# Order of the start-up work in a linear attention and two-layer expert kernel: a weight tile cast and split earlier, a last low part ahead of a piece's, k scaled ahead of two products

## The chip, the cores and the metric

The kernel runs on one core of one Trainium2 chip. The metric is the device time of one execution in microseconds (us); lower is better. Besides its time, one execution was recorded instruction by instruction by the hardware profiler. A core has five engines that run their own instruction streams and wait for each other through semaphores: TensorE (PE, matmuls), VectorE (DVE), ScalarE (ACT), GpSimd (POOL) and SyncE (SP, which here only issues DMAs). ScalarE issues DMAs as well.

## The reference, cut to what matters

```python
# r, k, v: (batch 4, heads 8, seq 768, dim 48); w, u: (heads, dim)
for t in range(S):
    cur = einsum('bhd,bhe->bhde', u * k_t, v_t)
    y_t = einsum('bhd,bhde->bhe', r_t, state + cur)
    state = w[:, :, None] * state + einsum('bhd,bhe->bhde', k_t, v_t)
x = y as (3072 tokens, 384)
x = ((x @ w1) * (x @ w2)) @ w3 @ w_out          # 384 -> 1024 -> 1024 -> 384
h = x @ w_in                                     # 384 -> 2048
out = (h * cos(h)) @ moe2_w_out                  # 2048 -> 384
```

All arrays are float32.

## The kernel before

**Matmuls in three passes.** Each operand of a large product is split into a high part (a cast to fp32r, `_h`) and a low part (the float32 value minus that, `_l`), and TensorE adds high x high, high x low and low x high. ScalarE casts the high parts, VectorE (GpSimd for a few) subtracts to get the low parts.

**Stages.** First the product w3 @ w_out (called w34, 1024 x 384) is made once, in eight row tiles f = 0..7 (`w34_whole` for 0 and 1, in plain float32; three passes for 2 to 7, in the loop of L1303). A tile f needs its w3 tile in SBUF, its high part (`w3t_high(f)`, ScalarE, L693), its low part (`w3t_low(f)`, VectorE, L951), and the low part of an earlier w34 tile (`w34_low(f-2)`, L956), which frees the PSUM bank. w3 tiles come in three buffers, loaded by `start_w3(f)` (a 512 KB DMA from ScalarE's queue); from tile 5 on such a load waits until the low part of tile f-3 was made. Then x (the attention's result) goes through w1 and w2 (`up_a`, `up_b`), a gate (`gate`, `high`, `low`) and w34 (`down`), in eight steps of eight slots. The second layer follows for the rest of the run.

**Attention.** The sequence is cut into 24 chunks of 128 tokens. Chunk n needs k and r scaled by powers of w, by dimension (`scale_k_dims`, `scale_r_dims`, VectorE, L873) and by token (`scale_k`, GpSimd, L442). The current token's own term is the sum over dimensions of k*u*r: `times_u` and `times_r` on GpSimd (L449, L456), `sum_kur` on VectorE (L895, makes z), then `diagonal` writes z on the diagonal of the scores (eight ScalarE instructions for chunks 0 to 2, L705, one GpSimd instruction later, L464). `take_sums` on VectorE (L914, L917) makes the two new states, each from a state that GpSimd has decayed (`decay_first`, `decay_second`), and masks the scores. TensorE does a chunk in a `burst(m, n)`: scores and sums of chunk m, outputs of chunk n. Bursts stand between other matmuls: burst(1, 0), burst(2, 1) and burst(None, 2) inside w34 tiles 3, 4 and 5, burst(3, None), (4, 3), (5, 4), (6, 5) in slots 0, 1, 3, 4 of the first step, and so on. Before a burst TensorE waits for the scaled k and r, v, the masked scores and the states. y is copied, stored to DRAM and loaded back as x.

**What sets the order.** The order on each engine is written out by hand: a list of calls for each engine ahead of the steps, and inside the steps dictionaries from a slot to a chunk (`scaled_at`, `raw_at`, `k_at`, `z_at`). An engine takes its list strictly in order. SyncE's list loads k, r (`load_krT`, `load_kr`) and v (`load_v`) of a chunk when its buffer is free; `load_v(2)` waits until burst(1, 0) is through.

w1, w2 and w_out come in pieces of 384 KB: `start_piece(i)` loads, `piece(i)` on ScalarE casts, `piece(i)` on VectorE subtracts. Pieces 4, 6, 8, 10 are w1 and 5, 7, 9, 11 are w2; piece 7 (the second of w2) is first needed in slot 1 of step 0. `start_piece(11)` waits for the low part of piece 7.

The profile leaves numbers out of names: `w_raw` is w3_raw, `w_l` is w34_l, w1_l or w2_l (by its line), `w_h` likewise.

Of the kernel before, what the change touches and what calls it, by code (L numbers as in the profile page):

```python
# [49 lines left out]
def build(nc, r, k, v, w, u, moe_w1, moe_w2, moe_w3t, moe_w_out, moe2_w_in, moe2_w_out,  # L50
# [11 lines left out]
    NF = FF // P  # L62
# [265 lines left out]
    for j in range(1, NSTEP - 1):  # L328
        for i in range(HC):
            n = HC * (j + 1) + i  # L330
            bursts[NF * j + 2 * i] = (n + 1 if n + 1 < NCH else None, n)
    scaled_at, raw_at, k_at, z_at = {2: 5, 3: 6, 5: 7}, {1: 5, 3: 6, 5: 7}, {2: 5, 3: 6, 6: 7}, {3: 5, 4: 6, 6: 7}
    for slot, (n, _) in bursts.items():
        if slot >= NF and n is not None and n + 1 < NCH:
            k_at[slot], raw_at[slot + 1], scaled_at[slot + 1], z_at[slot + 2] = n + 1, n + 1, n + 1, n + 1
# [100 lines left out]
    def _(pool):  # L436
        def scale_k(n):
            pool.wait_ge(s_kr[n % 2], 32 * (n // 2 + 1))
            if n >= 2:
                pool.wait_ge(s_x[0], 2 * (n - 1))  # L440
                pool.wait_ge(s_x[1], 2 * (n - 1))
            nc.gpsimd.tensor_tensor(k_sc[:, n % 2, :, 0:D], k_raw[:, n % 2, :, :], k_table[:, :, :],  # L442
                                    ALU.mult).then_inc(s_ksc, 1)

        def times_u(n):
            pool.wait_ge(s_kr[n % 2], 32 * (n // 2 + 1))
            if n >= 1:
                pool.wait_ge(s_kur, n)
            nc.gpsimd.tensor_tensor(ku[:, :, :], k_raw[:, n % 2, :, :], u_table[:, :, :],  # L449
                                    ALU.mult).then_inc(s_ku, 1)  # L450
# [8 lines left out]
        def diagonal(n):  # L459

            pool.wait_ge(s_z, n + 1)
            if n >= 2:
                pool.wait_ge(s_y, 2 * (n - 1))
            nc.gpsimd.tensor_tensor(  # L464
                scores[:, n % 2, :, :], ident_sub[:, :].unsqueeze(1).broadcast_to([P, H, SUB]),
                z[:, n % 2, :, :].broadcast_to([P, H, SUB]), ALU.mult).then_inc(s_diag, 1)
# [9 lines left out]
        def decay_first(n):  # L476
            if n % CH == 0:
                nc.gpsimd.memset(decayed0[:, :, :], 0.0).then_inc(s_dec0, 1)
            else:
                pool.wait_ge(s_S0, n + 1)  # L480
                nc.gpsimd.tensor_tensor(decayed0[:, :, :], state0[:, n % 2, :, 0:D],
                                        decay[:, :, :].broadcast_to([P, HP, D]), ALU.mult).then_inc(s_dec0, 1)
# [118 lines left out]
        decay_first(3)  # L601
        scale_k(3)
        diagonal(3)
        times_u(4)
        times_r(4)
        scale_k(4)
        diagonal(4)
        low(0)
        for slot in range(NF * NSTEP):
            if slot in z_at:  # L610
                diagonal(z_at[slot])
            if slot + 1 < NF * NSTEP:
                low(slot + 1)
            n, _ = bursts.get(slot, (None, None))
            if n is not None and n + 1 < NCH:
                decay_second(n)
                decay_first(n + 1)
            if slot in raw_at:
                times_u(raw_at[slot])
                times_r(raw_at[slot])  # L620
            if slot in k_at:
                scale_k(k_at[slot])

        def low2(n, par):

# [9 lines left out]
    def _(act):  # L635
# [46 lines left out]
        def start_w3(ft):  # L682
            if ft >= WHOLE + 3:
                act.wait_ge(s_wtl, ft - WHOLE - 2)
            elif ft >= 3:
                act.wait_ge(s_w34, ft - 2)
            act.dma_start(w3_raw[:, ft % 3, :, :], moe_w3t[ft]).then_inc(s_w3[ft % 3], 16)

        def w3t_high(ft):
            act.wait_ge(s_w3[ft % 3], 16 * (ft // 3 + 1))  # L690
            if ft >= WHOLE + 2:
                act.wait_ge(s_w34, ft - 1)
            nc.scalar.copy(w3t_h[:, ft % 2, :, :], w3_raw[:, ft % 3, :, :]).then_inc(s_wth, 1)  # L693
# [31 lines left out]
        w3t_high(2)  # L725
        w34_high(1)
        start_w3(4)
        act.wait_ge(s_halves, 4)
        diagonal(0)
        start_w3(5)  # L730
        w3t_high(3)
        start_piece(4)
        start_piece(5)
        w34_high(2)
# [128 lines left out]
    def _(dve):  # L863
# [27 lines left out]
        def sum_kur(n):  # L891
            dve.wait_ge(s_kur, n + 1)
            if n >= 2:
                dve.wait_ge(*diagonal_done(n - 2))
            nc.vector.tensor_reduce(z[:, n % 2, :, 0], kur[:, :, :], axis=AX.X, op=ALU.add).then_inc(s_z, 1)  # L895
# [47 lines left out]
        def piece(i):  # L943
            dve.wait_ge(s_sth, i + 1)
            _, high_part, low_part = piece_a(i)
            nc.vector.tensor_tensor(low_part, staged(A_SLOTS, i, low_part), high_part.bitcast(F32),
                                    ALU.subtract).then_inc(s_stl, 1)

        def w3t_low(ft):
            dve.wait_ge(s_wth, ft - WHOLE + 1)  # L950
            nc.vector.tensor_tensor(w3t_l[:, ft % 2, :, :], w3_raw[:, ft % 3, :, :],  # L951
                                    w3t_h[:, ft % 2, :, :].bitcast(F32), ALU.subtract).then_inc(s_wtl, 1)

        def w34_low(ft):
            dve.wait_ge(s_w34h, ft + 1)
            nc.vector.tensor_tensor(w34_l[:, ft, :], p_acc[ft % 2][:, 0:DM], w34_h[:, ft, :].bitcast(F32),  # L956
                                    ALU.subtract).then_inc(s_w34l, 1)
# [35 lines left out]
        w34_low(0)  # L993
        scale_r_dims(0)
        w3t_low(2)
        sum_kur(0)
        w34_low(1)
        take_sums(0)
        scale_k_dims(1)
        scale_r_dims(1)  # L1000
        w3t_low(3)
        w34_low(2)
        sum_kur(1)
        scale_k_dims(2)
# [18 lines left out]
        piece(6)  # L1023
        x_low(0, 0, 2)
        w34_low(6)
        piece(7)
        scale_k_dims(4)
        scale_r_dims(4)
        sum_kur(4)
        w34_low(7)  # L1030
        gate(0, 0)

        def y2_low(g, gg, t):
            dve.wait_ge(s_yh, KT * g + t + 1)
# [87 lines left out]
    def _(pe):  # L1122
# [105 lines left out]

        def down(n, f, j):
            pe.wait_ge(s_gl, n + 1)  # L1230
            if f == 0:
                pe.wait_ge(s_y2, j + 1)
            for t in range(KT):
                cols = slice(t * P, (t + 1) * P)
                ins = split_product(p_acc[t][:, 0:HT], lambda q: w34_h[:, q, cols], lambda q: w34_l[:, q, cols],
                                    lambda q: g1_h[:, q % 2, :], lambda q: g1_l[:, q % 2, :], [(f, f)],
                                    first=f == 0, last=f == NF - 1)
            if f == NF - 1:
                ins.then_inc(s_acc, 1)
# [63 lines left out]
        for f in range(WHOLE, NF):  # L1303
            pe.wait_ge(s_wtl, f - WHOLE + 1)
            pe.wait_ge(s_w34l, f - 1)
            for t in range(NF):
                w34_highs(f, t)
                w34_low_high(f, t)
                ins = w34_high_low(f, t)
                if (f, t) == (3, 1):  # L1310
                    burst(1, 0)
                elif (f, t) == (4, 2):
                    burst(2, 1)
                elif (f, t) == (5, 0):
                    burst(None, 2)
            ins.then_inc(s_w34, 1)
# [1 line left out]
        pe.wait_ge(s_xl, HC)  # L1318
        up_a(0, 0, 0)
        up_b(0, 0, 0)  # L1320
        pe.wait_ge(s_w34l, NF)


        for j in range(NSTEP):
# [93 lines left out]
```

## Time and profile before

| what | value |
|---|---|
| time, median of 3 runs | 811.67 us (810.39 to 812.17) |
| profiled execution, its own time | 812.03 us |
| profiled execution, span from first to last instruction | 810.5 us |
| TensorE busy | 800.0 us, 99% of the span |
| VectorE, ScalarE, GpSimd busy | 407.6, 380.7, 352.7 us |
| mean granted TensorE clock | 0.997 of full |
| chain that ended last, share of TensorE | 95% |
| TensorE busy in the first 100 us | 93.57 us |

The profiled execution took 1.5 us more than its span: what lies ahead of the first and behind the last instruction. TensorE's busy share is near 100% in nearly all of the 40 slices of the page, so only the few stretches in which it is idle, or runs at a lower clock, can be gained without taking matmuls away. They are in the first 100 us.

### The profile page before, as it was taken

To read this page: it belongs to the slowest core of one execution; us is meant where nothing else is said; L and a number is where in the kernel's file an instruction comes from. 1 tells how busy PE (TensorE), PEld (TensorE's weight loads), DVE (VectorE), ACT (ScalarE), POOL (GpSimd) and SP (SyncE) were. 2 spreads that over 40 slices of the span, in tenths; PEclk is the share of its full clock that TensorE was granted. 3 is DMA by queue.
4 is the path that set the end of the run, shared out by engine and by line. 5 is a ranking of instruction groups with operands and counts; after the bars stand their busy time and mean duration, and the time that the engine had idled before them with its cause. 6 is when DMAs were issued, how large, how long until landed. Compare 5 with 4: busy or idle time off the path is not lost.

```text
span 810.5 us, 16368 instructions
## 1 busy us (share of the span) xinstructions
PE 800.0 (99%) x6718; PEld 716.5 (88%) x6718; DVE 407.6 (50%) x649; ACT 380.7 (47%) x663; POOL 352.7 (44%) x312
## 2 busy tenths in 40 slices
PE   9899999999999999999999999999999999999998
PEld 6799999999999999999998888888888888888886
DVE  6684634333434434322359755554555555554653
ACT  4543222222222222222458667665665665766664
POOL 4644646455565546431214444333432432533432
PEclk9999999999999999999999999999999999999999
DMA  9883434252342523212322001001001001000001
GB/s 316 262 234 90 135 97 135 70 144 79 110 127 81 154 72 111 80 31 78 96 81 79 0 1 40 0 1 40 1 0 40 1 0 40 1 0 26 15 0 40
DMA packets 79054, 58.95 MB, mean 73 GB/s; under 512 B 23297, under 2 KB 72578, under 8 KB 78978
## 3 DMA queue, kind: packets, MB, share of 16 engines
q1 hardware_dynamic: 63554, 46.61, 19.4%
q10 hardware_dynamic: 15424, 11.28, 4.5%
q8 instruction: 53, 0.87, 0.5%
q14 instruction: 23, 0.19, 0.1%
HBM read 48.43 MB, written 9.44 MB: 71 GB/s over the span
## 4 chain that ended last, share of the span: by engine, by line
PE 95%; DMA 1%; DVE 1%; POOL 0%; ACTq 0%; ACT 0%; issue 0%; SPq 0%; POOLq 0%; DVEq 0%
PE p_h L1130 24%; PE p_acc L1130 13%; PE p_a L1130 12%; PE p_b L1130 12%; PE p_out L1346 8%; PE p_out L1345 8%; PE p_out L1349 8%; PE p_y L1149 3%; PE p_x L1144 2%; PE p_x L1140 2%; PE p_y L1155 1%; PE p_acc L1270 1%; DMA r_raw<-in_r_tokens 1%; PE p_acc L1276 1%; PE p_acc L1273 1%; DMA stage_a<-in_moe_w_out 1%
## 5 line engine op out<-in xcount | busy, mean ns | idle before, releaser
L627 POOL TENSOR_TENSOR g_l<-g,g_h 128x512 fp32r<-128x512 f32 x96 | 149.9, 1562 | 240.9 <-ACT g_h L810 240.9
L493 POOL TENSOR_TENSOR g_l<-g,g_h 128x384 fp32r<-128x384 f32 x64 | 72.5, 1133 | 157.4 <-ACT g_h L661 157.4
L1079 DVE TENSOR_TENSOR g<-angle,p_h 128x512 f32<-128x512 f32 x96 | 65.8, 686 | 109.1 <-ACT angle L819 109.1
L1130 PE MATMUL p_h<-y_h,wi_h 128*128 128x512 f32 x288 | 112.1, 389 | 0.0
L1130 PE MATMUL p_h<-y_l,wi_h 128*128 128x512 f32 x288 | 112.1, 389 | 0.0
L1345 PE MATMUL p_out<-g_h,wq_l 128*128 128x512 f32 x288 | 112.0, 389 | 0.0
L1346 PE MATMUL p_out<-g_h,wq_h 128*128 128x512 f32 x288 | 112.0, 389 | 0.0
L1130 PE MATMUL p_h<-y_h,wi_l 128*128 128x512 f32 x288 | 112.0, 389 | 0.0
L810 ACT CAST g_h<-g 128x512 fp32r<-128x512 f32 x96 | 59.7, 622 | 66.9 <-PE p_out L1349 42.2
L661 ACT CAST g_h<-g 128x384 fp32r<-128x384 f32 x64 | 32.9, 515 | 115.0 <-DVE g L935 115.0
L815 ACT ACTIVATE angle<-angle 128x512 f32<-128x512 f32 x96 | 60.6, 632 | 49.7 <-DVE angle L1089 49.7
L935 DVE TENSOR_TENSOR g<-a_sb,p_b 128x384 f32<-128x384 f32 x64 | 35.2, 550 | 93.8 <-PE p_b L1130 93.8
L1349 PE MATMUL p_out<-g_l,wq_h 128*128 128x512 f32 x288 | 80.9, 389 | 0.0
L657 ACT COPY a_sb<-p_a 128x384 f32<-128x384 f32 x64 | 30.8, 482 | 94.9 <-PE p_a L1130 86.9
L1089 DVE SCALAR_TENSOR_TENSOR angle<-turns,angle 128x512 f32<-128x512 int32 x96 | 71.3, 743 | 3.3
L819 ACT ACTIVATE angle<-angle,half_pi 128x512 f32<-128x512 f32 x96 | 69.5, 724 | 3.1
L1086 DVE SCALAR_TENSOR_TENSOR angle<-turns,p_h 128x512 f32<-128x512 int32 x96 | 65.4, 682 | 3.0 <-ACT turns L803 3.0
L1130 PE MATMUL p_acc<-g_h,w_l 128*128 128x384 f32 x192 | 66.7, 347 | 0.0
L1130 PE MATMUL p_a<-x_h,w_l 128*128 128x384 f32 x192 | 64.2, 335 | 0.8 <-DVE w_l L956 0.8
L1130 PE MATMUL p_acc<-g_l,w_h 128*128 128x384 f32 x192 | 64.4, 336 | 0.0
L1130 PE MATMUL p_acc<-g_h,w_h 128*128 128x384 f32 x192 | 64.4, 335 | 0.0
L1130 PE MATMUL p_b<-x_h,w_h 128*128 128x384 f32 x192 | 64.2, 334 | 0.0
(110 smaller groups left out, 1716.4 us busy)
## 6 DMA issues: line engine op xcount, KB each, us to landing
kT_raw<-in_k_dims SPq DMA_DIRECT2D x24, 256.0 KB, 3.2
rT_raw<-in_r_dims SPq DMA_DIRECT2D x24, 256.0 KB, 4.5
v_raw<-in_v_tokens SPq DMA_DIRECT2D x24, 256.0 KB, 2.8
k_raw<-in_k_tokens SPq DMA_DIRECT2D x24, 192.0 KB, 3.7
r_raw<-in_r_tokens SPq DMA_DIRECT2D x24, 192.0 KB, 4.4
x_raw<-y_transposed SPq DMA_DIRECT2D x24, 192.0 KB, 2.7
out<-out_sb SPq DMA_DIRECT2D x18, 256.0 KB, 2.2
w_raw<-in_moe_w3t ACTq DMA_DIRECT2D x8, 512.0 KB, 6.6
```

Of the source, the lines that this page charges most:

```text
L493: nc.gpsimd.tensor_tensor(g1_l[:, n % 2, :], g1[:, n % 2, :], g1_h[:, n % 2, :].bitcast(F32), ALU.subtract).then_inc(s_gl, 1)
L627: nc.gpsimd.tensor_tensor(g2_l[:, par, :], g2[:, par, :], g2_h[:, par, :].bitcast(F32), ALU.subtract).then_inc(s_g2l, 1)
L810: nc.scalar.copy(g2_h[:, n % 2, :], g2[:, n % 2, :]).then_inc(s_g2h, 1)
L815: nc.scalar.activation(angle[:, n % 2, :], angle[:, n % 2, :], ACT.Abs).then_inc(s_ang, 1)
L819: nc.scalar.activation(angle[:, n % 2, :], angle[:, n % 2, :], ACT.Sin, bias=half_pi[:, :], scale=-1.0).then_inc(s_sin, 1)
L1079: nc.vector.tensor_tensor(g2[:, n % 2, :], angle[:, n % 2, :], p_h[n % 4][:, :], ALU.mult).then_inc(s_g2, 1)
L1086: nc.vector.scalar_tensor_tensor(out=angle[:, n % 2, :], in0=turns[:, n % 2, :], scalar=-TWO_PI_HI, in1=p_h[n % 4][:, :], op0=ALU.mult, op ...
L1089: nc.vector.scalar_tensor_tensor(out=angle[:, n % 2, :], in0=turns[:, n % 2, :], scalar=-TWO_PI_LO, in1=angle[:, n % 2, :], op0=ALU.mult, ...
L1130: ins = mm(dst, lhs(x), rhs(y), start=first and q == 0 and p == 0, stop=last and q == len(tiles) - 1 and p == 2)
L1345: mm(bank[t][:, :], wq_l[:, f, cols], g2_h[:, f % 2, :], start=f == 0, stop=False)
L1346: mm(bank[t][:, :], wq_h[:, f, cols], g2_h[:, f % 2, :], start=False, stop=False)
L1349: ins = mm(bank[t][:, :], wq_h[:, f, t * P:(t + 1) * P], g2_l[:, f % 2, :], start=False, stop=f == NF2 - 1)
```

## The change

Four reorderings, with no operation added or taken away.

1. ScalarE: `start_w3(5)` and `w3t_high(3)` stand ahead of the eight instructions of `diagonal(0)`. VectorE: `w34_low(1)` ahead of `sum_kur(0)`, and `w3t_low(3)` ahead of `take_sums(0)` instead of behind the scaling of chunk 1. burst(1, 0) moves from behind the second to behind the third of eight steps of w34 tile 3.
2. VectorE: `piece(7)` goes from behind `w34_low(6)` to behind `gate(0, 0)`, so that `scale_k_dims(4)`, `scale_r_dims(4)` and `w34_low(7)` come before it. TensorE waits for all low parts of w34 ahead of `down(0)` and no more ahead of step 0.
3. `sum_kur(4)` goes into slot 0, and GpSimd's `diagonal(4)` with it, behind `low(0)`.
4. GpSimd: `scale_k(n)` ahead of `times_u(n)` and `times_r(n)`, for chunk 4 ahead of the steps and for chunk 6 in slot 3 of step 0 (elsewhere the two are in different slots).

```diff
--- before.py
+++ after.py
@@ -329,7 +329,7 @@
         for i in range(HC):
             n = HC * (j + 1) + i
             bursts[NF * j + 2 * i] = (n + 1 if n + 1 < NCH else None, n)
-    scaled_at, raw_at, k_at, z_at = {2: 5, 3: 6, 5: 7}, {1: 5, 3: 6, 5: 7}, {2: 5, 3: 6, 6: 7}, {3: 5, 4: 6, 6: 7}
+    scaled_at, raw_at, k_at, z_at = {2: 5, 3: 6, 5: 7}, {1: 5, 3: 6, 5: 7}, {2: 5, 3: 6, 6: 7}, {0: 4, 3: 5, 4: 6, 6: 7}
     for slot, (n, _) in bursts.items():
         if slot >= NF and n is not None and n + 1 < NCH:
             k_at[slot], raw_at[slot + 1], scaled_at[slot + 1], z_at[slot + 2] = n + 1, n + 1, n + 1, n + 1
@@ -601,10 +601,9 @@
         decay_first(3)
         scale_k(3)
         diagonal(3)
+        scale_k(4)
         times_u(4)
         times_r(4)
-        scale_k(4)
-        diagonal(4)
         low(0)
         for slot in range(NF * NSTEP):
             if slot in z_at:
@@ -615,11 +614,11 @@
             if n is not None and n + 1 < NCH:
                 decay_second(n)
                 decay_first(n + 1)
+            if slot in k_at:
+                scale_k(k_at[slot])
             if slot in raw_at:
                 times_u(raw_at[slot])
                 times_r(raw_at[slot])
-            if slot in k_at:
-                scale_k(k_at[slot])
 
         def low2(n, par):
 
@@ -725,10 +724,10 @@
         w3t_high(2)
         w34_high(1)
         start_w3(4)
+        start_w3(5)
+        w3t_high(3)
         act.wait_ge(s_halves, 4)
         diagonal(0)
-        start_w3(5)
-        w3t_high(3)
         start_piece(4)
         start_piece(5)
         w34_high(2)
@@ -993,12 +992,12 @@
         w34_low(0)
         scale_r_dims(0)
         w3t_low(2)
+        w34_low(1)
         sum_kur(0)
-        w34_low(1)
+        w3t_low(3)
         take_sums(0)
         scale_k_dims(1)
         scale_r_dims(1)
-        w3t_low(3)
         w34_low(2)
         sum_kur(1)
         scale_k_dims(2)
@@ -1023,12 +1022,11 @@
         piece(6)
         x_low(0, 0, 2)
         w34_low(6)
-        piece(7)
         scale_k_dims(4)
         scale_r_dims(4)
-        sum_kur(4)
         w34_low(7)
         gate(0, 0)
+        piece(7)
 
         def y2_low(g, gg, t):
             dve.wait_ge(s_yh, KT * g + t + 1)
@@ -1228,6 +1226,8 @@
 
         def down(n, f, j):
             pe.wait_ge(s_gl, n + 1)
+            if n == 0:
+                pe.wait_ge(s_w34l, NF)
             if f == 0:
                 pe.wait_ge(s_y2, j + 1)
             for t in range(KT):
@@ -1307,7 +1307,7 @@
                 w34_highs(f, t)
                 w34_low_high(f, t)
                 ins = w34_high_low(f, t)
-                if (f, t) == (3, 1):
+                if (f, t) == (3, 2):
                     burst(1, 0)
                 elif (f, t) == (4, 2):
                     burst(2, 1)
@@ -1318,7 +1318,6 @@
         pe.wait_ge(s_xl, HC)
         up_a(0, 0, 0)
         up_b(0, 0, 0)
-        pe.wait_ge(s_w34l, NF)
 
 
         for j in range(NSTEP):
```

VectorE at the first w34 tiles of three passes, before (w3t_l is a w3 tile's low part, w34_l a w34 tile's, z the sum of chunk 0, state1, scores and state0 make up `take_sums(0)`, kT_sc and rT_sc the scaling of chunk 1):

```order
L951 TENSOR_TENSOR w3t_l<-w3_raw,w3t_h 128x1024 [waits w3t_high]
L895 TENSOR_REDUCE z<-kur 128x8 [waits kur_ready]
L956 TENSOR_TENSOR w34_l<-p_acc1,w34_h 128x384 [waits w34_high]
L914 TENSOR_TENSOR state1<-decayed0,p_x0 128x4x48 [waits first_state_decayed,scores_and_sums_done0]
L917 COPY_PREDICATED scores<-later,p_x0 128x4x64 [waits early_diagonal_set,half_masks_ready]
L917 COPY_PREDICATED scores<-later,p_x1 128x4x64 [waits scores_and_sums_done1]
L914 TENSOR_TENSOR state0<-decayed1,p_x1 128x4x48 [waits second_state_decayed]
L873 TENSOR_TENSOR kT_sc<-kT_raw,powers 128x512 [waits krT_loaded1]
L873 TENSOR_TENSOR rT_sc<-rT_raw,powers 128x512 [waits krT_loaded1]
L951 TENSOR_TENSOR w3t_l<-w3_raw,w3t_h 128x1024 [waits w3t_high]
L956 TENSOR_TENSOR w34_l<-p_acc0,w34_h 128x384 [waits w34_high]
```

And in the changed kernel:

```order
L950 TENSOR_TENSOR w3t_l<-w3_raw,w3t_h 128x1024 [waits w3t_high]
L955 TENSOR_TENSOR w34_l<-p_acc1,w34_h 128x384 [waits w34_high]
L894 TENSOR_REDUCE z<-kur 128x8 [waits kur_ready]
L950 TENSOR_TENSOR w3t_l<-w3_raw,w3t_h 128x1024 [waits w3t_high]
L913 TENSOR_TENSOR state1<-decayed0,p_x0 128x4x48 [waits first_state_decayed,scores_and_sums_done0]
L916 COPY_PREDICATED scores<-later,p_x0 128x4x64 [waits early_diagonal_set,half_masks_ready]
L916 COPY_PREDICATED scores<-later,p_x1 128x4x64 [waits scores_and_sums_done1]
L913 TENSOR_TENSOR state0<-decayed1,p_x1 128x4x48 [waits second_state_decayed]
L872 TENSOR_TENSOR kT_sc<-kT_raw,powers 128x512 [waits krT_loaded1]
L872 TENSOR_TENSOR rT_sc<-rT_raw,powers 128x512 [waits krT_loaded1]
L955 TENSOR_TENSOR w34_l<-p_acc0,w34_h 128x384 [waits w34_high]
```

The second w3t_l (tile 3) stands three rows behind the first, where nine were; the first w34_l is ahead of z; `take_sums(0)` begins one row later.

VectorE at the end of w34, before (w2_l is piece 7, kT_sc and rT_sc chunk 4, the last w34_l tile 7, g1 the gates of slots 0 and 1):

```order
L956 TENSOR_TENSOR w34_l<-p_acc0,w34_h 128x384 [waits w34_high]
L946 TENSOR_TENSOR w2_l<-stage_more,w2_h 128x3x256 [waits piece_high]
L873 TENSOR_TENSOR kT_sc<-kT_raw,powers 128x512 [waits scores_and_sums_done1,scores_and_sums_done0,krT_loaded0]
L873 TENSOR_TENSOR rT_sc<-rT_raw,powers 128x512 [waits y_done,krT_loaded0]
L895 TENSOR_REDUCE z<-kur 128x8 [waits early_diagonal_set,kur_ready]
L956 TENSOR_TENSOR w34_l<-p_acc1,w34_h 128x384 [waits w34_high]
L935 TENSOR_TENSOR g1<-a_sb,p_b 128x384 [waits a_copied,b_done] x2
```

And in the changed kernel:

```order
L955 TENSOR_TENSOR w34_l<-p_acc0,w34_h 128x384 [waits w34_high]
L872 TENSOR_TENSOR kT_sc<-kT_raw,powers 128x512 [waits scores_and_sums_done1,scores_and_sums_done0,krT_loaded0]
L872 TENSOR_TENSOR rT_sc<-rT_raw,powers 128x512 [waits y_done,krT_loaded0]
L955 TENSOR_TENSOR w34_l<-p_acc1,w34_h 128x384 [waits w34_high]
L934 TENSOR_TENSOR g1<-a_sb,p_b 128x384 [waits a_copied,b_done]
L945 TENSOR_TENSOR w2_l<-stage_more,w2_h 128x3x256 [waits piece_high]
L894 TENSOR_REDUCE z<-kur 128x8 [waits early_diagonal_set,kur_ready]
```

The last w34_l comes three rows behind the one before it instead of five, and w2_l and z stand between the two gates.

GpSimd in slots 3 and 4 of step 0, before (the memset is `decay_first` of chunk 6, where a new sequence starts; ku, kur, k_sc and scores, which is `diagonal`, are all of chunk 6):

```order
L478 MEMSET decayed0 128x192
L449 TENSOR_TENSOR ku<-k_raw,u_table 128x384 [waits kur_ready,kr_loaded0]
L456 TENSOR_TENSOR kur<-ku,r_raw 128x384 [waits z_ready,ku_ready]
L442 TENSOR_TENSOR k_sc<-k_raw,k_table 128x8x48 [waits scores_and_sums_done1,scores_and_sums_done0,kr_loaded0]
L464 TENSOR_TENSOR scores<-ident_sub,z 128x512 [waits y_done,z_ready]
L493 TENSOR_TENSOR g1_l<-g1,g1_h 128x384 [waits g1_high]
```

And in the changed kernel:

```order
L478 MEMSET decayed0 128x192
L442 TENSOR_TENSOR k_sc<-k_raw,k_table 128x8x48 [waits scores_and_sums_done1,scores_and_sums_done0,kr_loaded0]
L449 TENSOR_TENSOR ku<-k_raw,u_table 128x384 [waits kur_ready,kr_loaded0]
L456 TENSOR_TENSOR kur<-ku,r_raw 128x384 [waits z_ready,ku_ready]
L464 TENSOR_TENSOR scores<-ident_sub,z 128x512 [waits y_done,z_ready]
L493 TENSOR_TENSOR g1_l<-g1,g1_h 128x384 [waits g1_high]
```

k_sc of chunk 6 is now ahead of ku and kur; the rows around the three stand as they did.

## Rows read from the trace of the kernel before

**Rows 1.** the page: busy time, share of the span and instructions of each engine

```profile
PE 800.0 (99%) x6718; PEld 716.5 (88%) x6718; DVE 407.6 (50%) x649; ACT 380.7 (47%) x663; POOL 352.7 (44%) x312
```

**Rows 2.** all waits of TensorE: waiting line, releaser, us in total, times, longest

```profile
PE p_acc L1270 <- DVE w3t_l L951: 3.1, 1, 3.1
...
PE p_a L1130 <- DVE w_l L956: 0.8, 1, 0.8
...
PE p_y L1149 <- issue: 0.6, 1, 0.6
```

**Rows 3.** two windows: length, busy of PE, PEld, DVE, ACT, POOL, clock, DMA, GB/s

```profile
27.00:28.00 1.00, 1.00 (x4) 1.00 (x4) 0.57 (x2) 0.83 (x1) 1.00 (x2) 0.50 1.14 332
...
60.00:61.00 1.00, 0.19 (x2) 0.08 (x1) 1.00 (x3) 0.00 (x0) 0.52 (x1) 1.00 0.19 55
```

**Rows 4.** TensorE in order of time: start, length, instruction, idle before it

```profile
23.28 0.34 PE L1276 MATMUL p_acc<-wo_l,w3t_h 128*128 128x384 f32 x1
...
26.75 0.49 PE L1270 MATMUL p_acc<-wo_h,w3t_h 128*128 128x384 f32 x1 [3.13 <-DVE w3t_l L951]
...
28.77 0.37 PE L1149 MATMUL p_y<-scores,v_raw 64*64 64x64 f32 x1
...
31.87 0.44 PE L1270 MATMUL p_acc<-wo_h,w3t_h 128*128 128x384 f32 x1
...
36.74 0.27 PE L1149 MATMUL p_y<-scores,v_raw 64*64 64x64 f32 x1
...
39.11 0.45 PE L1270 MATMUL p_acc<-wo_h,w3t_h 128*128 128x384 f32 x1
```

**Rows 5.** VectorE in order of time, 19 to 37 us

```profile
19.45 0.55 DVE L895 TENSOR_REDUCE z<-kur 128x8 f32<-128x384 f32 x1 [1.97 <-POOL kur L456]
...
22.23 0.78 DVE L917 COPY_PREDICATED scores<-later,p_x 128x256 f32<-128x256 int32 x2 [1.50 <-ACT scores L705]
...
23.77 0.99 DVE L873 TENSOR_TENSOR rT_sc<-rT_raw,powers 128x512 f32<-128x512 f32 x1
...
24.68 2.01 DVE L951 TENSOR_TENSOR w3t_l<-w_raw,w3t_h 128x1024 fp32r<-128x1024 f32 x1
...
36.84 1.23 DVE L951 TENSOR_TENSOR w3t_l<-w_raw,w3t_h 128x1024 fp32r<-128x1024 f32 x1 [0.48 <-ACT w3t_h L693]
```

**Rows 6.** ScalarE in order of time, 17 to 23 us

```profile
17.48 0.48 ACT L697 CAST w_h<-p_acc 128x384 fp32r<-128x384 f32 x1 [3.74 <-PE p_acc L1284]
...
22.04 1.03 ACT L693 CAST w3t_h<-w_raw 128x1024 fp32r<-128x1024 f32 x1
```

**Rows 7.** DMAs issued at 11.89, 15.79, 19.83, 20.34: KB, us to landing

```profile
w_raw<-in_moe_w3t ACTq DMA_DIRECT2D x1, 512.0 KB, 5.4
...
v_raw<-in_v_tokens SPq DMA_DIRECT2D x1, 256.0 KB, 5.1
...
r_raw<-in_r_tokens SPq DMA_DIRECT2D x1, 192.0 KB, 7.6
...
w_raw<-in_moe_w3t ACTq DMA_DIRECT2D x1, 512.0 KB, 7.4
```

**Rows 8.** GpSimd in order of time, 25 to 32 us, and at 89 us

```profile
25.69 1.87 POOL L456 TENSOR_TENSOR kur<-ku,r_raw 128x384 f32<-128x384 f32 x1
...
27.54 1.01 POOL L442 TENSOR_TENSOR k_sc<-k_raw,k_table 128x384 f32<-128x384 f32 x1
...
31.88 0.50 POOL L473 TENSOR_TENSOR decayed<-state,decay 128x192 f32<-128x192 f32 x1
...
88.98 1.72 POOL L442 TENSOR_TENSOR k_sc<-k_raw,k_table 128x384 f32<-128x384 f32 x1
```

**Rows 9.** VectorE in order of time, 55 to 61 us

```profile
55.42 1.67 DVE L946 TENSOR_TENSOR w_l<-stage_more,w_h 128x768 fp32r<-128x768 f32 x1
...
60.33 0.54 DVE L956 TENSOR_TENSOR w_l<-p_acc,w_h 128x384 fp32r<-128x384 f32 x1
```

**Rows 10.** TensorE in order of time, around 90.9 us

```profile
90.90 0.24 PE L1149 MATMUL p_y<-scores,v_raw 64*64 64x64 f32 x1 [0.61 <-issue]
```


## The prediction

> **What bounds the kernel now.** The page comes first. TensorE is busy for 800.0 of 810.5 us [rows 1], so the run ends when TensorE has worked off its stream, and a reordering can only take away time in which TensorE stands still or runs at a lower clock. The list of TensorE's waits is second. Beyond the start of the run it has three entries [rows 2]: 3.1 us ahead of w34 tile 3 (for the tile's low part of w3), 0.8 us ahead of slot 1's w1 product (for the last low part of w34), and 0.6 us ahead of a burst, put down to "issue". The windows are third: after the 3.1 us wait the granted clock is 0.50, which is the 1.2 GHz level, while around the 0.8 us wait it stays at 1.00, the 2.4 GHz level [rows 3]. Last come the engines' rows in order of time around the three places. Nothing after the first step of eight waits.
>
> **Wait one: w34 tile 3.** The last matmul of tile 2 starts at 23.28 and the first of tile 3 at 26.75 [rows 4]. Matmuls of this shape follow each other every 0.18 us (27 of them, with one warm start, between 31.87 and 36.74, [rows 4]), so 3.47 - 0.18 = 3.29 us are lost. VectorE makes the low part at 24.68 to 26.69, behind the masks at 22.23, which waited for ScalarE's eight diagonals, and behind the scaling that ends at 24.76 [rows 5]. ScalarE casts the tile only at 22.04 though it could after 17.96 [rows 6], and the tile, loaded from 11.89 on, landed 5.4 us later, at 17.3 [rows 7]. In the changed kernel ScalarE issues one DMA more and casts at about 18.3 to 19.3. VectorE does the w34 low part at 18.0, the sum z at 19.45 as before [rows 5], then the low part of tile 3 from 20.0 on: 1.23 us at best, 2.01 at worst [rows 5]. It is there at 21.2 to 22.0, ahead of the 23.46 at which TensorE asks. The masks still wait for the diagonals until 22.2, so what follows them on VectorE stays where it is, and the scaled r of chunk 1 is ready at 24.8.
>
> The clock: after the wait, six matmuls take 2.02 us (26.75 to 28.77) where 6 x 0.18 = 1.08 would do, and burst(1, 0) takes 31.87 - 28.77 = 3.10 against 39.11 - 36.74 = 2.37 for burst(2, 1) at full clock [rows 4]. That is 0.94 + 0.73 = 1.67 us that come back if the wait goes. Together 4.96 us.
>
> burst(1, 0) now comes behind nine matmuls: 23.46 + 9 x 0.18 = 25.1, past the 24.8 at which its r is scaled. Behind two steps, as before, it would come at 24.5 and wait 0.3.
>
> **Wait two: step 0.** VectorE's last low part of w34 starts at 60.33 and ends at 60.87, because the low part of piece 7 (1.67 us from 55.42) and z of chunk 4 stand ahead of it [rows 9]. Without them it moves up by about 1.67 + 0.5, to before 59, and TensorE goes on: 0.8 us gone [rows 2]. TensorE asks at 60.1 by the wait's length. Piece 7 and z then run between the first two gates, where VectorE only waits for TensorE's next two products and the burst behind them. Piece 7 is needed a slot later; a DMA issue of ScalarE waits for it, with a copy queued behind, whose reader is the second gate. I cost this at nothing, since TensorE asks for that gate only behind a burst; without cover it would be about the 0.55 of z [rows 5].
>
> **Wait three: burst(6, 5).** It starts at 90.90 after 0.61 us [rows 10], and GpSimd's k_sc of chunk 6 ends at 88.98 + 1.72 = 90.70 [rows 8]. Ahead of ku and kur, each 1.01 or more, it ends over 2 us earlier, and the burst does not wait. kur and z of chunk 6 end up to 1.72 us later, and a gate stands behind z; TensorE asks for that gate behind a burst and a w1 product, 2.37 + 9 x 0.18 = 4.0 us later: nothing. If it did cost, it would be the excess over 4.0.
>
> **What comes in: burst(2, 1).** This is the place to look at, for the work ahead of it does not all move up with TensorE. Without waits TensorE gets there at 25.1 + 2.37 + 15 x 0.18 + 9 x 0.18 = 31.8, against 36.74 before [rows 4]. It needs, first, a chain: k and r of chunk 2 (r issued at 19.83 landed at 27.4, [rows 7]), on GpSimd k_sc, ku, kur (each 1.01 us alone and up to 1.87 beside VectorE, [rows 8]), the decay of the state (0.50), on VectorE the new state (0.4, as one of two masks that take 0.78) and the scaling of r (0.99, [rows 5]). k_sc starts at 27.6, as it did at 27.54. It now runs beside the low part of tile 4, so I take 1.44 for it, 1.2 for ku, 1.02 for kur, and 0.15 between them: decay from 31.4, state from 31.9, scaled r ready at 33.3. With 1.01 for all three it is 32.7, with 1.87 for all three 35.1. Second, v of chunk 2, whose load starts when burst(1, 0) is through, now at 27.5, in traffic of 332 GB/s [rows 3]. v of chunk 1 landed 5.1 us after its issue [rows 7]: 32.6; at the 7.6 of the slowest r it would be 35.1. I take the chain's 33.3, a new wait of 1.5 us, since that is the later by the nearest rows. The ends are 0.9 us (32.7) and 3.3 us (35.1); below 0.9 it goes only if k_sc starts before 27.5.
>
> The moved w3 load, 512 KB, was issued at 20.34 [rows 7] and enters ScalarE's queue some 2.4 us earlier now, ahead of k and r of chunk 2. By order of issue these would land later by up to its own share, 512 KB at 332 GB/s, 1.5 us. Before, r landed at 27.4 and this load at 27.7 [rows 7], so r was already waiting out most of it, and I take 0.1. In the Trainium skill, page DMA: Bandwidth & Descriptors, section Queues, rings and completion order, each DMA engine takes turns between the queues of SyncE and ScalarE packet by packet. By that rule r would land where it did, or earlier, since ScalarE's queue gives it no more than its turn, and the new wait would be 0.1 us shorter; by order of issue it would be up to 1.4 longer. That r took 7.6 us while a load issued 0.5 us behind it took 7.4 agrees with turns more than with order.
>
> The beside-VectorE lengths show in this trace: the same low part takes 1.23 us with GpSimd idle and 2.01 beside kur, and kur 1.87 [rows 5, 8]. The page SBUF — State Buffer of the Trainium skill, section Who interferes with whom, says that a VectorE operation with two SBUF inputs and a GpSimd operation shut each other out of a shared port pair. By full exclusion the two would take 1.23 + 1.01 us together, which is 2.24; the trace, with 2.01 and 1.87 side by side, agrees roughly.
>
> Will the new wait drop the clock? The wait of 0.8 us did not, the one of 3.1 did [rows 2, 3]. 1.5 is nearer to the first. If it did, 1.67 us would go again.
>
> burst(None, 2) follows the new burst(2, 1) at the old distance of about 5.7 us. VectorE's and ScalarE's work between them fitted in before without a wait [rows 2], but its first link, z of chunk 2, then had its inputs early and now comes behind the scaled r. I cost nothing there; the z itself, 0.55, is what it could be short of.
>
> **The sum.** 3.29 + 1.67 + 0.81 + 0.61 = 6.4 us go, 1.5 come: 4.9 us net. The profiled execution took 812.03 us in all, so 807.1; it is 0.36 above the median of the runs, 811.67, so the median becomes 806.8.
>
> **Rivals.**
> - *Hardly a new wait.* r of chunk 2 lands earlier than it did, GpSimd starts k_sc as soon as kur of chunk 1 is through, which without VectorE beside it (1.01 for 1.87, [rows 8]) is at 26.7, and v takes less than its 5.1. Then burst(2, 1) finds its inputs at 32.7 - 0.9 = 31.8. For it: r was the one slow load of its group. Against: three things have to go well. 811.67 - 6.4 = 805.3 us.
> - *The wait moves and takes the clock.* v takes 6.2 us or more, the wait is 2.4 us or longer and the clock falls to 1.2 GHz: 805.3 + 2.4 + 1.67 = 809.4 us. For it: [rows 7] have a 7.6; against: 2.4 is not 3.1.
> - *Nothing gained: the attention chain sets the pace.* If each burst's inputs hang on the chunk before (masks, states, v, x back from DRAM) rather than on TensorE, burst(2, 1) or burst(None, 2) gives all back: 811 to 812.5. Against: none of the three early bursts waited before [rows 2].
> - *Slower.* One mechanism: the earlier w3 load pushes k and r of chunk 2 back, GpSimd's three operations and the decay behind them, and burst(2, 1) with them. It decides from the point where r lands so late that the wait and a fall of the clock exceed 6.4, a wait of over 4.8 us; at 7 us of wait with the clock's 1.67 it is 805.3 + 8.7 = 814.0. r would have to land at 33 instead of 27.4, over three times what 512 KB can add.
>
> **Chances.** The forecast 0.60 (its own range 805.9 to 808.3), hardly a new wait 0.16, wait and clock 0.13, nothing gained 0.07, slower 0.04. The range for 8 in 10 goes from 805.0 to 809.4. A change under 0.2%, 1.6 us, can't be told from none here: faster 0.88, within 0.08, slower 0.04.
>
> **What would show it.** TensorE's waits: no entry for w3t_l, none for w_l, none at the burst near 86, and one new entry of 0.5 to 3 us in a burst at 32 to 33 us, behind scaled r, the state or v. The clock stays at 1.00 through 27 to 31 us. Tile 3 starts 0.2 us after tile 2's last matmul, and step 0 begins some 4 to 5 us earlier than before. The prediction is wrong if a wait of 3 us or more stands ahead of burst(2, 1), or if a second wait appears at tile 4 (its low part is due at 30.1, and I expect it at 29 to 29.7) or at burst(None, 2).

## Time and profile after: the result

The changed kernel takes 810.16 us (median of 22 runs, 808.11 to 811.97), and the kernel before, timed beside it, 811.9 (22 runs): a ratio of 0.998, 95% interval 0.9971 to 0.9989, so 1.7 us faster where 4.9 were forecast. 810.16 lies outside the predicted range. The profiled execution of the changed kernel took 808.74 us with a span of 807.2, against 812.03 and 810.5.

All waits of TensorE in the changed kernel (waiting line, releaser, us in total, times, longest). It answers to [rows 2]; the entry for `state` belongs to the start of the run and is the same before:

```profile
PE p_y L1147 <- DMA v_raw<-in_v_tokens: 3.4, 1, 3.4
PE p_b L1291 <- DVE state L960: 1.8, 1, 1.8
```

The three waits of before (3.1, 0.8, 0.6) are gone, and one of 3.4 has come. The page's busy line, for [rows 1]:

```profile
PE 797.7 (99%) x6718; PEld 715.1 (89%) x6718; DVE 403.9 (50%) x649; ACT 380.7 (47%) x663; POOL 350.5 (43%) x312
```

TensorE in order of time around tile 3 and around the new wait, for [rows 4]:

```profile
23.06 0.34 PE L1276 MATMUL p_acc<-wo_l,w3t_h 128*128 128x384 f32 x1
23.23 0.34 PE L1270 MATMUL p_acc<-wo_h,w3t_h 128*128 128x384 f32 x1
...
35.25 0.24 PE L1147 MATMUL p_y<-scores,v_raw 64*64 64x64 f32 x1 [3.38 <-DMA v_raw<-in_v_tokens]
```

The matmuls run into tile 3 at their pitch of 0.17 to 0.18 us. VectorE, for [rows 5]: the low part of tile 3 is made at 20.16 in 1.21 us, and the masks, at 22.47, still wait 0.83 us for the diagonals. Further on the new state, which burst(2, 1) needs, waits for GpSimd's decay:

```profile
20.16 1.21 DVE L950 TENSOR_TENSOR w3t_l<-w_raw,w3t_h 128x1024 fp32r<-128x1024 f32 x1
...
33.02 0.35 DVE L913 TENSOR_TENSOR state<-decayed,p_x 128x192 f32<-128x192 f32 x1 [2.56 <-POOL decayed L473]
```

GpSimd, for [rows 8]. k of chunk 2 is scaled at 29.39, not at 27.6, since it waits 2.45 us for r:

```profile
29.39 1.02 POOL L442 TENSOR_TENSOR k_sc<-k_raw,k_table 128x384 f32<-128x384 f32 x1 [2.45 <-DMA r_raw<-in_r_tokens]
30.37 1.01 POOL L449 TENSOR_TENSOR ku<-k_raw,u_table 128x384 f32<-128x384 f32 x1
```

For [rows 7]: loads of chunk 2 issued at 17.18, 20.07 and 27.89, and ScalarE's two w3 loads of 17.3 and 17.7 in one line. The moved one is the second of these; it took 8.5 us, and the first 7.4 (KB, median us to landing):

```profile
rT_raw<-in_r_dims SPq DMA_DIRECT2D x1, 256.0 KB, 10.3
...
w_raw<-in_moe_w3t ACTq DMA_DIRECT2D x2, 512.0 KB, 7.9
...
r_raw<-in_r_tokens SPq DMA_DIRECT2D x1, 192.0 KB, 9.3
...
v_raw<-in_v_tokens SPq DMA_DIRECT2D x1, 256.0 KB, 7.1
```

r of chunk 2 lands at 29.4 (27.4 before), and v, which can only be loaded into its buffer once burst(1, 0) has read the old one, at 35.0. That is where TensorE starts again. The windows, for [rows 3], are one microsecond inside the wait and one behind it:

```profile
32.00:33.00 1.00, 0.00 (x0) 0.00 (x0) 0.00 (x0) 0.98 (x1) 0.92 (x2) 1.00 1.18 329
...
36.00:37.00 1.00, 1.00 (x63) 1.00 (x57) 0.38 (x1) 1.00 (x4) 1.00 (x1) 1.00 0.09 16
```

In this execution the clock stays at its 2.4 GHz level (1.00), which is not typical. In the 14 profiled executions of this document, a mean granted clock of 0.999 or 1.000 goes with no fall of the clock behind a wait, and 0.998 or less with one. By this mark the clock fell in 18 of the changed kernel's 22 runs (median 810.28); the other four have a median of 808.44. The profiled pair compares a fall before with none after: 6.4 us go, the clock's 1.67 among them, and 3.4 come, 3.0 net for a measured 3.3 (812.03 to 808.74). The remaining 1.4 to 1.8 us, from 808.74 or 808.44 up to 810.16 or 810.28, are the clock.

Neither is the wait's length typical. p_start and no_kfirst, below, have the same orders up to burst(2, 1), and there it measured 2.3 and 2.7 us: a new wait of 2.3 to 3.4 us in three executions of one start-up.

### The profile page after: what moved, and what is told of

Read it like the earlier page. It is cut to its first block, busy times and chain, and to the rows that moved or that the text cites. A ratio compares the mean times of both kernels' runs of the same rounds, so it can differ in the third digit from the quotient of the medians.

```text
span 807.2 us, 16367 instructions
## 1 busy us (share of the span) xinstructions
PE 797.7 (99%) x6718; PEld 715.1 (89%) x6718; DVE 403.9 (50%) x649; ACT 380.7 (47%) x663; POOL 350.5 (43%) x312
## 4 chain that ended last, share of the span: by engine, by line
PE 95%; DMA 2%; POOL 1%; issue 0%; SPq 0%; DVE 0%; ACTq 0%; ACT 0%; POOLq 0%
PE p_h L1128 24%; PE p_acc L1128 13%; PE p_b L1128 12%; PE p_a L1128 12%; PE p_out L1345 8%; PE p_out L1344 8%; PE p_out L1348 8%; PE p_y L1147 3%; PE p_x L1142 2%; PE p_x L1138 2%; PE p_y L1153 1%; DMA v_raw<-in_v_tokens 1%; DMA r_raw<-in_r_tokens 1%; PE p_acc L1270 1%; DMA stage_a<-in_moe_w_out 1%; PE p_acc L1273 1%
```

## The experiments

Each was timed beside the kernel before, in three groups on three chips. The kernel before had medians of 812.13 (beside p_start, p_end, p_kfirst, v_own), 811.41 (w3_late, own_w3_late, k_fill, all_loads) and 811.98 (pool_order, fill_before, no_kfirst, end_kfirst). A median of one group can therefore be off by some 0.7 us against one of another; the ratios, each to the kernel before of its own group, are the safer comparison. The changed kernel's is 0.998.

**p_start**, the first part alone:

```diff
-        act.wait_ge(s_halves, 4)
-        diagonal(0)
         start_w3(5)
         w3t_high(3)
+        act.wait_ge(s_halves, 4)
+        diagonal(0)
...
+        w34_low(1)
         sum_kur(0)
-        w34_low(1)
+        w3t_low(3)
         take_sums(0)
```

> Part 1 alone on the kernel before (early cast and low part of w3 tile 3, early third w3 load, burst(1, 0) behind three steps). Theory A, the start-up is paced by DMA landings: the 3.1 us wait at tile 3 goes, but a wait of 3 to 3.6 us stands ahead of burst(2, 1), on v of chunk 2; the waits of 0.8 and 0.6 us stay. Span 809 to 810.5, and the median within 1 us of before. Theory B, the parts work only together and part 1 has no wait of its own: no wait at burst(2, 1), median 5 us below before.

810.95 us, ratio 0.9988 (0.9979 to 0.9997): 1.0 us. The wait moved to v, with 2.3 us in place of the 3 to 3.6 expected, and the two later ones (0.5, 0.65) stayed.

```profile
34.81 0.24 PE L1149 MATMUL p_y<-scores,v_raw 64*64 64x64 f32 x1 [2.33 <-DMA v_raw<-in_v_tokens]
```

Here the clock fell behind a wait of only 2.33 us (the window behind it, clock in the third figure from the end):

```profile
36.00:37.00 1.00, 1.00 (x39) 1.00 (x33) 0.13 (x2) 0.87 (x2) 0.91 (x1) 0.50 0.17 49
```

**p_end**, the w34 low part ahead of the piece's and of z:

```diff
         w34_low(6)
-        piece(7)
         scale_k_dims(4)
         scale_r_dims(4)
-        sum_kur(4)
         w34_low(7)
         gate(0, 0)
+        piece(7)
```

> Parts 2 and 3 alone (piece 7 behind the first gate, z of chunk 4 in slot 0, the wait for w34's low parts ahead of down(0)). Theory A: worth what it takes away, 0.8 to 1.1 us, and no wait at slot 1's product; the 3.1 us wait and the one of 0.6 stay. Theory B, the delayed low part of piece 7 and z cost as much again further on: a new wait of 0.5 us or more in the first three slots, median within 0.3 us of before.

811.52 us, ratio 0.9993 (0.9984 to 1.0002). The time alone tells little; the waits do: the 0.8 is gone, and the other two are there, 0.6 at burst(6, 5) and this one:

```profile
PE p_acc L1270 <- DVE w3t_l L950: 3.7, 1, 3.7
```

This execution shows one thing more. Its clock stood at 1.2 GHz for 6.8 us, from 25.6 to 32.4, with a mean granted clock of 0.996; in the five other profiled executions in which it fell (before, p_start, p_kfirst, end_kfirst, w3_late; means 0.997 and 0.998) it stood there for 3.4 us each. Among the 27 runs of the kernel before in the third group, 13 have a mean of 0.995 or 0.996 and a median of 812.63 us, and 14 have 0.997 or 0.998 and 811.5. A longer stretch at the lower level is the likely reason; p_end's is the only such run with a trace.

**p_kfirst**, k of a chunk scaled first:

```diff
+        scale_k(4)
         times_u(4)
         times_r(4)
-        scale_k(4)
```

> Part 4 alone (k scaled ahead of the two products, chunks 4 and 6). Theory A: the 0.6 us wait ahead of burst(6, 5) goes, nothing else, 0.6 to 0.7 us. Theory B, that wait was for something else than k_sc (v of chunk 6, the masks): it stays at 0.4 us or more.

811.91 us, ratio 1.0001 (0.9992 to 1.001): nothing, though the 0.6 is gone. kur of chunk 4 ends later, VectorE's z waits for it, and behind z stands the last w34 low part; so the wait for that part, 0.8 before, becomes 1.8. VectorE, then TensorE:

```profile
60.98 0.55 DVE L895 TENSOR_REDUCE z<-kur 128x8 f32<-128x384 f32 x1 [0.89 <-POOL kur L456]
61.45 0.55 DVE L956 TENSOR_TENSOR w_l<-p_acc,w_h 128x384 fp32r<-128x384 f32 x1
```

```profile
62.06 0.45 PE L1130 MATMUL p_a<-x_h,w_l 128*128 128x384 f32 x1 [1.82 <-DVE w_l L956]
```

**end_kfirst** (p_end and p_kfirst together) and **no_kfirst** (the changed kernel without p_kfirst) test this interaction from both sides.

> The kernel before with the last low part moved ahead of the piece's and with k scaled first, but without the earlier w3 tile at the start. Each of the two alone gave 0.6 and 0.0, since k first alone made the wait for w_l longer (1.82 for 0.81 us). Theory A: with w34's low part out of the way that wait is gone and k first pays its own 0.6: 1.2 to 1.4 us below the kernel before. Theory B: the gains add as measured, 0.6 below.

> The changed kernel without its last part (k of a chunk is scaled behind its u and r products, as before). Theory A: the wait of 0.6 us in step 0 is back, and the median is 0.5 to 0.7 above the changed kernel's 810.16, so 810.8. Theory B: the parts hide one another and it is the same as the changed kernel.

end_kfirst: 810.73, ratio 0.9989 (0.998 to 0.9998), 0.9 us (1.2 by the medians). The interval holds both theories' figures, 0.6 and 1.2 to 1.4, so the time does not decide. The waits do: neither the one for `w_l` nor the one for "issue" is left, while p_kfirst alone had a `w_l` wait of 1.82. Besides the one at the start of the run, this is all:

```profile
PE p_acc L1270 <- DVE w3t_l L950: 3.5, 1, 3.5
```

no_kfirst: 811.34, ratio 0.9992 (0.9983 to 1.0001), 1.2 above the changed kernel by the medians and 1.0 by the ratios, where 0.5 to 0.7 were expected. The intervals of the two overlap, so the time does not decide here either; "issue 0.6" is back in its waits. Four of its 11 runs have a granted clock of 0.995 (median 811.9), and 3 of the changed kernel's 22. That can be the other half; why these runs are more frequent here is open.

**v_own**: v of chunk 2 gets a buffer of its own and is loaded right behind k and r of the chunk, some 7 us earlier.

```diff
+    def v_of(n):
+
+        return V2 if n == 2 else v_raw[:, n % 2, :, :]
...
         load_krT(2)
         load_kr(2)
+        load_v(2)
```

> The changed kernel with v of chunk 2 in a buffer of its own (the first 512 columns of the idle stage_more), loaded right behind k and r of chunk 2 instead of behind burst(1, 0). Theory A, v's landing is the last of two late inputs: the wait ahead of burst(2, 1) falls from 3.4 to about 2.3 us, where the scaled r of chunk 2 is ready (34.0 in the changed kernel's trace), and is put down to VectorE; the clock falls in fewer runs, so the median is 1 to 2 us below the changed kernel's 810.2. Theory B, the DMA engines' total load sets the time, so that whatever is moved ahead pushes r of chunk 2 back by as much: the wait stays at 3.2 us or more.

807.9 us (5 runs), ratio 0.995 (0.9936 to 0.9964): 2.3 us below the changed kernel, 2.4 by the ratios. The wait is not gone; it has another releaser:

```profile
34.01 0.24 PE L1162 MATMUL p_y<-scores,v_raw 64*64 64x64 f32 x1 [1.99 <-DVE rT_sc L887]
```

This is the chain that the prediction worked out, with r landing at 29.2 instead of 27.4. And the clock fell in one run of five, not in four of five.

**w3_late**: the changed kernel, its moved load put back where it was.

```diff
         start_w3(4)
-        start_w3(5)
         w3t_high(3)
         act.wait_ge(s_halves, 4)
         diagonal(0)
+        start_w3(5)
```

> The changed kernel with only the load of w3 tile 5 put back behind the diagonals of chunk 0; the early cast and low part of tile 3 stay. Theory A, v of chunk 2 lands last, and it stands behind the same bytes wherever this load is: r of chunk 2 lands near 27.4 again instead of 29.4 and GpSimd starts k_sc some 2 us earlier, but the wait ahead of burst(2, 1) stays at 3 us or more and the median within 0.6 us of the changed kernel. Theory B, the earlier w3 load is what made the new wait: it falls to 1.5 us and the median to 807.

809.94 us (12 runs), ratio 0.9976 (0.9967 to 0.9985), not to be told from the changed kernel. The wait is 2.4 us, between the two theories (3 or more, 1.5), and v, issued at 28.2, took 6.6 us even so. r, issued at 20.37, took 6.9 us in place of 9.3 and landed at 27.3; k is scaled at 27.34.

This pair overstates what the moved load costs r. Over all profiled executions, r of chunk 2 takes 8.0, 8.1, 8.2, 9.0 and 9.3 us with the load ahead of it (k_fill, p_start, no_kfirst, v_own, the changed kernel) and 6.3, 6.4, 6.4, 6.6, 6.9, 7.3, 7.6, 7.8 and 8.2 with the load behind it (fill_before, p_end, p_kfirst, pool_order, w3_late, all_loads, before, own_w3_late, end_kfirst). The medians, 8.2 and 6.9, differ by 1.3 us, and kernels with one and the same start-up differ by as much (before 7.6, p_kfirst 6.4, end_kfirst 8.2).

```profile
35.11 0.34 PE L1147 MATMUL p_y<-scores,v_raw 64*64 64x64 f32 x1 [2.38 <-DMA v_raw<-in_v_tokens]
```

**own_w3_late**: both edits, v_own's and w3_late's.

> The changed kernel with both: v of chunk 2 in its own buffer, loaded early, and the load of w3 tile 5 behind the diagonals. With v out of the way the chain from r of chunk 2 decides (2.0 us of wait in the kernel with v alone). Theory A, order of issue decides when r lands: r near 27.5, scaled r at 32.0 to 32.3, a wait of 0.3 to 0.8 us, median 1 us below that kernel's 807.9 and no run with a low clock. Theory B, the two queues take turns and r lands near 29 all the same: wait and median as there.

806.99 us (6 runs), ratio 0.9945 (0.9932 to 0.9957). With v out of the way and r at 27.8, TensorE's wait is 1.5 us and not the 0.3 to 0.8 expected here. It is the prediction's own figure, for its own releaser, and the clock fell in none of six runs:

```profile
33.61 0.24 PE L1162 MATMUL p_y<-scores,v_raw 64*64 64x64 f32 x1 [1.51 <-DVE rT_sc L887]
```

GpSimd's rows show what is left of the chain: ku takes 2.00 us beside VectorE's low part (27.98 to 30.02), and the decay stands behind ku and kur, at 31.95. That the prediction's 1.5 came out is in part luck: it had 1.44 for k_sc and 1.2 for ku, which took 1.05 and 2.00.

```profile
28.90 2.00 POOL L464 TENSOR_TENSOR ku<-k_raw,u_table 128x384 f32<-128x384 f32 x1
```

**all_loads**: own_w3_late with ScalarE's next three loads issued later too.

```diff
-        start_piece(4)
-        start_piece(5)
         w34_high(2)
-        start_w3(6)
         w3t_high(4)
+        start_piece(4)
+        start_piece(5)
         diagonal(1)
         copy_y(0)
+        start_w3(6)
```

> As the kernel with v in its own buffer and w3 tile 5 late, and besides pieces 4 and 5 (768 KB) loaded behind the cast of tile 4 instead of ahead of w34_high(2), and w3 tile 6 loaded behind the copy of y of chunk 0. Theory A, DMA landings in order of issue set the start-up: k, r and v of chunk 2 land by 27, GpSimd goes from kur of chunk 1 straight to k_sc at about 27.1, and the wait ahead of burst(2, 1) is under 0.5 us; median 805.5 to 806.5. Theory B, the delayed pieces are late themselves: a new wait on piece 4 or 5 or behind burst(None, 2), median no better than the kernel without it.

807.38 us (6 runs), ratio 0.9946 (0.9934 to 0.9958), wait 1.70 where under 0.5 was expected: no better. r took 7.3 us for 7.8 and k_sc starts 0.2 us earlier, but it takes 1.53 us beside VectorE's low part, then ku 2.00: GpSimd's operations ahead of the decay set the wait.

**pool_order**: own_w3_late with the decay ahead of ku and kur.

```diff
         scale_k(2)
+        decay_second(1)
         times_u(2)
         times_r(2)
-        decay_second(1)
         decay_first(2)
```

> Everything of own_w3_late, with GpSimd's order in burst 1 changed to: k of chunk 2 scaled, the decay's second part of chunk 1, k times u, r times k times u, the decay's first part of chunk 2. In own_w3_late the decay that the state waits for stood behind ku (2.00 us) and kur, and the matmuls ahead of burst(2, 1) waited 1.5 us. Theory A: GpSimd's order sets that wait. Without those two ahead the decay ends some 2.5 to 3 us earlier, the wait goes to 0 to 0.5 us, and the median to about 805.6 (own_w3_late: 806.99). Theory B: VectorE's scaled masks of chunk 2 are then late instead, and a wait of 1 us or more shows a burst later: median 807.

807.67 us (5 runs), ratio 0.9956 (0.9942 to 0.9969). The first half of theory A held: the decay starts at 29.75, for 31.95, and the burst at 31.89 waits 0.2 us. The median of 805.6 did not come. As theory B had it, a wait of 1.16 us shows a burst later, but not because the masks of chunk 2 are later than they were: they start at 37.95, in own_w3_late at 38.53. TensorE moved up by 1.7 us and they by 0.6. They hang on z of chunk 2 (32.68, for 33.43), on ScalarE's eight diagonals (2.02 us) and its cast of piece 4 (0.82), and on VectorE's low part of piece 4 (1.72), which stands in the list ahead of them. Whether that low part could go behind the masks was not tried.

```profile
38.77 0.68 PE L1162 MATMUL p_y<-scores,stage_more 64*64 64x64 f32 x16 [1.16 <-DVE scores L931]
```

(`stage_more` is v of chunk 2 here.) The span is 805.1 against 805.2. In two of the five runs the clock fell (0.997; 808.61 and 809.13), although no wait of the profiled one behind the start of the run is longer than 1.2 us; the runs in which it fell have no trace.

**k_fill** and **fill_before** price the clock. Each puts 16 idle matmuls, about 2.9 us, into TensorE's wait: in the changed kernel ahead of burst(2, 1), in the kernel before ahead of tile 3.

```diff
+                    for _ in range(16):
+                        mm(p_b[:, 0:DM], wo_h[:, 0, 0:P], wo_h[:, 0, :], start=True, stop=True)
                     burst(2, 1)
```

> The changed kernel with 16 more matmuls of 128x384 ahead of burst(2, 1), into a bank that nobody reads yet; they leave the result as it is and take 16 x 0.173 = 2.8 us of the 3.4 us for which TensorE waits there. It measures what the clock takes. Theory A, the wait's own length and the fall of the clock behind it are two costs: burst(2, 1) starts at the same time, no run has a low clock behind it, and the median falls from 810.2 to 808.5 to 808.9. Theory B, the clock costs nothing and the spread of the runs has another reason: the median stays within 0.5 us of the changed kernel's.

> The kernel before, with 16 more matmuls of 128x384 into a bank that is overwritten later, put in the place where TensorE waits 3.1 us ahead of w3's fourth tile. They add no work beyond the wait. Theory A: what the wait costs beyond its length is the clock that falls behind it (1.67 us in the prediction's sum): the clock stays at its upper level there, and the median is 1.3 to 1.7 us below the kernel before. Theory B: the matmuls behind the wait were not set by the clock: no change.

k_fill: 808.74 us (10 runs), ratio 0.9969 (0.9959 to 0.9978), with burst(2, 1) at 35.16, for 35.25. That is 1.4 below the changed kernel by the medians, but 0.9 by the ratios, and the intervals overlap, so its price is loose. The clock is not: no run of the ten is below 0.999, where 18 of 22 were. fill_before: 810.03 (11 runs), ratio 0.9978 (0.9969 to 0.9987), 1.8 below the kernel before that was timed beside it, again no run of 11 below 0.999, where all 27 of the kernel before were. Work that computes nothing makes the kernel before faster, as much as the whole change did. fill_before's rows at the wait:

```profile
23.17 2.96 PE L1306 MATMUL p_b<-wo_h 128*128 128x384 f32 x16
27.10 0.44 PE L1270 MATMUL p_acc<-wo_h,w3t_h 128*128 128x384 f32 x1 [0.97 <-DVE w3t_l L951]
```

## Why the prediction was wrong

**Wait one, wait two, wait three: right.** 3.29, 0.81 and 0.61 us are gone from the waits, by the mechanisms named: tile 3's low part at 20.16, in the 1.2 us of its lower bound; no wait for `w_l`; no "issue" at burst(6, 5). One thing was left out at wait three, which priced only chunk 6. k of chunk 4 is scaled first too, and its z, later by that, costs nothing only because wait two's edit takes the w34 low part out from behind it; alone that wait grows by 1.0 us while 0.6 is gained (p_kfirst).

**The clock's 1.67 us at wait one: right in size.** fill_before measures 1.8 (1.1 to 2.5) for it; at the new place the two groups of the changed kernel's runs are 1.8 apart and k_fill gives 0.9 to 1.4.

**What comes in, burst(2, 1): the place right, the size wrong.** The step put v's landing at 5.1 us after its issue, by v of chunk 1 [rows 7], and the wait at 1.5 us by the chain. v took 7.1 us: 27.9 + 7.1 = 35.0, a wait of 3.4. That is the upper end (35.1, 3.3) that the prediction had worked out from the slowest r and then did not take. In the other executions with v loaded there it took 6.2 to 6.6 us (p_start, no_kfirst, k_fill, w3_late), so 5.1 was short in all five, and the profiled 7.1 was the longest. Nearer rows stood in the trace of the kernel before: at the very time at which v would be issued, r of chunk 3 (issued at 27.97) took 6.1 us and a w3 load (26.7) 6.3, while the 5.1 was of a load issued 12 us earlier. With 6.1 to 6.3 the sum gives a wait of 1.8 to 2.0 and not 1.5. The measured 3.4 is past the 3 us from which the prediction called itself wrong. What is shown: v_own frees v, and the wait falls to 2.0.

**The moved w3 load: wrong.** 0.1 us was taken. r of chunk 2 took 9.3 us for 7.6 and landed at 29.4; w3_late, with only this load put back, has 6.9 and 27.3. The argument that r "was already waiting out most of it" fails: the load was issued 0.5 us behind r before, and is 2.4 us ahead of it now. The 1.5 us by order of issue, which the step bounded it with, was the nearer figure: 1.3 us between the medians of the five executions with the load ahead and the nine with it behind, 2.1 in landing time and 2.4 in length in the one pair. The Trainium skill (DMA: Bandwidth & Descriptors, Queues, rings and completion order) lets each engine take turns between the two queues packet by packet, and the prediction read from it that r would not be late. The runs disagree with that reading, not with turns as such. A reason that fits both is that with a 512 KB load on the other queue r gets its turn only part of the time, and so does what its own queue holds ahead of it; this is argued and not shown. rT, just ahead of r, took 10.3 us for 6.8 in the pair of profiles, but 5.7 in k_fill, with the load ahead there too. In the changed kernel v hides this error; r's landing is what v_own still waits for.

**Will the new wait drop the clock: wrong.** "No" rested on 1.5 us. It fell in 18 of 22 runs, worth 1.4 us between the profiled execution and the median. The three kernels with this start-up (waits of 2.3, 2.7 and 3.4 us in their profiled executions) have 38 falls in 44 runs together. The others line up by the wait that their one profiled execution shows: own_w3_late, 1.5 us, 0 of 6 runs; all_loads, 1.7, 0 of 6; v_own, 2.0, 1 of 5; w3_late, 2.4, 10 of 12. pool_order does not fit the line: 1.2 us at most behind the start of the run, and 2 of 5. A wait's length differs from one execution to the next by 1 us, so no limit can be read from this. The prediction's rival "the wait moves and takes the clock" had this mechanism and 809.4 us, with 0.13. Its condition was wrong by its own sum, though: v at 6.2 us lands at 33.7, a wait of 1.9 and not 2.4.

**The sum** of what failed is 3.4 - 1.5 = 1.9 and the clock's 1.4: 3.3 of the forecast's 4.9. 1.6 are left, and 1.7 were measured. That it comes out so closely is in part luck, since the 3.4 is the longest of three. own_w3_late removes both causes and gains 4.5 us by its ratio (3.5 to 5.5), which holds the forecast's 4.9: the rest of the forecast's sum stands. own_w3_late, all_loads, v_own and pool_order can't be told apart by their intervals.

**The other clauses.** No second wait came at tile 4 or burst(None, 2), so "I cost nothing there" held for the changed kernel. That burst has little slack, though: pool_order, with TensorE 3.4 us earlier, waits there. One slip of the sum made no difference: by its own terms, with 0.15 between GpSimd's operations, the chain's upper end is 35.25 and not 35.1.

## What to carry to other kernels

When a wait on the busy engine is removed, price the next one from the inputs that do not move with it, and take the length of a transfer from its neighbours in time, not from an earlier load of the same tensor. Read a transfer's length in several profiled executions before putting a difference down to an edit: here one pair gave 2.4 us, and the medians of fourteen executions 1.3. Where a DMA is issued earlier, look at every load on both queues behind it. A stall behind which the clock falls costs more than its length (1.8 us more here), so idle matmuls in it can be worth trying where it can't be removed.

## What the runs showed of the hardware

- With a 512 KB load issued from ScalarE 1.4 to 2.4 us ahead of a 192 KB load from SyncE, instead of some 0.5 us behind it, the latter takes 8.0 to 9.3 us in five executions instead of 6.3 to 8.2 in nine, in traffic of 330 to 374 GB/s (means of 3 us stretches from 17 to 29 us in before, the changed kernel and w3_late).
- The same stall does not always drop the clock: of runs of one program 4 in 22 kept 2.4 GHz. Within the changed kernel this makes 808.44 against 810.28 us. A comparison of two single profiles would have given 3.3 us for a change worth 1.7.
- When the clock fell it stood at 1.2 GHz for 3.4 us in five profiled executions and for 6.8 us in a sixth, behind waits of 2.3 to 3.7 us.
- GpSimd's ku takes 1.01 us with VectorE idle (the changed kernel) and 2.00 beside VectorE's low part (own_w3_late). It started there 1.5 us earlier, because r had landed earlier.
